# Attention and two gated layers on one core: the first pass's tokens rounded on VectorE instead of ScalarE

## What was changed

The seven roundings of pass 0 leave ScalarE's stream. VectorE does them instead, as copies of the same 128 x 768 elements, after the same units 6, 7 and 10 to 14 of its own stream. For that its loop over pairs of units, written before with registers, is written out unit by unit. The roundings of the later passes stay on ScalarE.

```diff
@@ -622,9 +622,7 @@
             def split_b(p, n):
 
                 m = B_ORDER[n]
-                if p == 0 and n < 2:
-                    act_e.wait_ge(x_first, 16)
-                if n == (2 if p == 0 else 0):
+                if n == 0:
                     act_e.wait_ge(x_in, 16 * (p + 1))
                 if n == 0:
                     if p >= 2:
@@ -650,10 +648,6 @@
             exps_full(1, 1)
             for u in range(1, UNITS - 1):
                 unit(u, u % 2)
-                if u in (6, 7):
-                    split_b(0, u - 6)
-                if u >= 10:
-                    split_b(0, u - 8)
             u = UNITS - 1
             unit(u, 1, after=False)
             take_full(u)
@@ -781,6 +775,17 @@
                 if before:
                     copy_pooled(u - 1)
                     combine(u - 1, h - 1 + par, pn)
+
+            def round_first(n):
+
+                m = B_ORDER[n]
+                if n < 2:
+                    dve.wait_ge(x_first, 16)
+                elif n == 2:
+                    dve.wait_ge(x_in, 16)
+                else:
+                    dve.wait_ge(t_sum, n - 2)
+                nc.vector.tensor_copy(b_mat[0][:, 0, m], b_source(m)).then_inc(b_hi, 1)
 
             def split_b(p, n):
 
@@ -879,11 +884,12 @@
             top_rest(0, 0)
             negate(0, True, 0)
             unit(0, 0, 0, before=False)
-            unit(1, 0, 1)
-            unit(2, 1, 0)
-            with dve.Fori(1, UNITS // 2 - 1) as h:
-                unit(2 * h + 1, h, 1)
-                unit(2 * h + 2, h + 1, 0)
+            for u in range(1, UNITS - 1):
+                unit(u, u // 2, u % 2)
+                if u in (6, 7):
+                    round_first(u - 6)
+                if u >= 10:
+                    round_first(u - 8)
             unit(UNITS - 1, UNITS // 2 - 1, 1, after=False)
 
             for F in range(STEPS):
```

## What the kernel has to compute

```python
def _attn_ref(q, k, v):                      # (4, 8, 576, 64) each
    # pooled attention: means of 4 neighbouring rows
    out_d = sm_attn(q_d, k_d, v_d)           # 144 x 144 per head
    out_up = np.repeat(out_d, 4, axis=2)
    # local attention: only |i - j| < 4
    scores = np.where(mask, scale * q @ k.T, -1e9)
    out_local = softmax(scores) @ v
    return out_up + out_local

def reference(...):
    x = attention, as (2304 tokens, 512)
    x = (sigmoid(x @ w_gate) * (x @ w_val)) @ w_out            # layer 1, d_ff 1536
    g = x @ w_gate2
    return (g * sigmoid(g) * (x @ w_val2)) @ w_out2            # layer 2
```

## Baseline

| | before |
|---|---|
| median of 3 runs, us | 959.1 (957.31 to 959.81) |
| profiled execution, us | 957.58 |
| its span, us | 955.8 |
| TensorE busy | 942.6 us (99%) |
| VectorE busy | 720.6 us (75%) |
| ScalarE busy | 338.0 us (35%) |
| GpSimd busy | 329.6 us (34%) |

### Its profile

The page is one execution under the profiler, slowest core; times in us unless marked ns, Lnnn a source line. Parts: engine busy times, 40 slices in busy tenths (PEclk is TensorE's granted clock), DMA queues, the critical chain, the costliest instruction groups (busy, mean ns, idle before and its releaser), DMA issues.

```text
span 955.8 us, 16404 instructions
## 1 busy us (share of the span) xinstructions
PE 942.6 (99%) x6014; PEld 910.0 (95%) x6014; DVE 720.6 (75%) x1220; ACT 338.0 (35%) x861; POOL 329.6 (34%) x298
## 2 busy tenths in 40 slices
PE   8999999999999999999999999999999999999998
PEld 5777789999999999999999999999999999999998
DVE  5988768677677677677777787887787887777776
ACT  7999945443121221121222343442222211111111
POOL 7577968997103000003002678883012000000000
PEclk9999999999999999999999999999999999999999
DMA  8687568866985555775553886667865555755552
GB/s 294 212 275 242 217 218 328 356 264 270 358 303 204 199 199 206 287 262 213 218 217 145 326 318 265 264 251 304 317 222 212 218 217 214 256 223 200 198 198 89
DMA packets 43609, 233.61 MB, mean 244 GB/s; under 512 B 4624, under 2 KB 5904, under 8 KB 34320
## 3 DMA queue, kind: packets, MB, share of 16 engines
q1 hardware_dynamic: 43536, 232.66, 65.5%
HBM read 161.86 MB, written 70.78 MB: 243 GB/s over the span
## 4 chain that ended last, share of the span: by engine, by line
PE 85%; ACT 12%; DMA 1%; DVE 1%; issue 1%; SPq 0%; DVEq 0%
PE ps L1061 18%; PE ps L1063 18%; PE ps L1062 18%; PE ps L1070 11%; PE ps L1072 10%; PE ps L1071 10%; ACT p_loc L553 5%; ACT p_pool L570 2%; ACT pt_loc L579 1%; ACT p_loc L563 1%; DMA x_raw<-activations 1%; ACT b_mat L634 1%; ACT pt_pool L590 1%; ACT pt_loc L585 0%; DMA consts<-in_constants 0%
## 5 line engine op out<-in xcount | busy, mean ns | idle before, releaser
L1061 PE MATMUL ps<-b_mat,a_mat 128*128 128x384 f32 x1008 | 338.4, 336 | 2.0 <-issue 1.1
L1062 PE MATMUL ps<-b_mat,a_mat 128*128 128x384 f32 x1008 | 337.5, 335 | 0.0
L1063 PE MATMUL ps<-b_mat,a_mat 128*128 128x384 f32 x1008 | 337.3, 335 | 0.0
L686 ACT ACTIVATE ps<-gate 128x768 f32<-128x768 f32 x72 | 58.8, 816 | 399.8 <-DVE gate L857 399.8
L1061 PEld LDWEIGHTS ps<-b_mat,a_mat 128*128 128x128 f32 x1008 | 189.6, 188 | 4.4 <-issue 2.4
L1070 PE MATMUL ps<-h_mat,o_mat 128*128 128x384 f32 x576 | 192.8, 335 | 0.2 <-DVE h_mat L799 0.2
L1072 PE MATMUL ps<-h_mat,o_mat 128*128 128x384 f32 x576 | 192.5, 334 | 0.0
L1071 PE MATMUL ps<-h_mat,o_mat 128*128 128x384 f32 x576 | 192.4, 334 | 0.0
L1063 PEld LDWEIGHTS ps<-b_mat,a_mat 128*128 128x128 f32 x1008 | 189.8, 188 | 0.0
L1062 PEld LDWEIGHTS ps<-b_mat,a_mat 128*128 128x128 f32 x1008 | 189.7, 188 | 0.0
L815 DVE TENSOR_TENSOR y_sum<-ps,y_sum 128x384 f32<-128x384 f32 x240 | 132.6, 553 | 65.0 <-PE ps L1072 65.0
(11 more groups left out here) (82 smaller groups left out, 1169.3 us busy)
## 6 DMA issues: line engine op xcount, KB each, us to landing
a_mat<-a_kept SPq DMA_DIRECT2D x48, 1792.0 KB, 7.3
a_kept<-a_mat SPq DMA_DIRECT2D x24, 1792.0 KB, 8.0
o_mat<-o_kept SPq DMA_DIRECT2D x48, 512.0 KB, 7.5
a_raw<-in_w_in SPq DMA_DIRECT2D x24, 512.0 KB, 3.6
o_kept<-o_mat SPq DMA_DIRECT2D x24, 512.0 KB, 3.9
qk_in<-in_qk_t SPq DMA_DIRECT2D x16, 576.0 KB, 5.5
x_raw<-activations SPq DMA_DIRECT2D x5, 1536.0 KB, 10.8
o_raw<-in_w_out SPq DMA_DIRECT2D x24, 256.0 KB, 3.0
```

The lines of the kernel that those rows point to most:

```text
L686: nc.scalar.activation(both, gate[:], ACT.Sigmoid).then_inc(sig_done, 1)
L1061: nc.tensor.matmul(dst, w[:, 0, :], x[:, 0, :], start=(c == 0), stop=False)
L1062: nc.tensor.matmul(dst, w[:, 0, :], x[:, 1, :], start=False, stop=False)
L1063: last = nc.tensor.matmul(dst, w[:, 1, :], x[:, 0, :], start=False, stop=(c == 1))
```

## Expected

During attention VectorE, with TensorE's scores and products between its steps, was to replace ScalarE as the limit. Gains of 0.73 + 1.0 + 0.4, about 2.1 us, gave 957.0 us against 959.1, range 954.2 to 960.0 us.

## Measured

Change in run time: +0.4%.

The kernel got slower: 964.85 us in the median of 20 runs (957.64 to 974.68), against 960.05 us (956.51 to 967.71, 20 runs) before; the ratio is 1.004, with a 95% interval of 1.0022 to 1.0058. Ratios here compare only executions at most 1.5% above the fastest of their kernel (the one of 974.68 us is left out), so that they differ a little from the quotient of the medians.

The account below looks back on a forecast made before the run.

Parts of the forecast that it names:

- strongest way to a slower kernel: Attention: beside busy GpSimd the copy takes 1.4 us or more, VectorE's turn 7.7 us; near 961 us; slower by over 0.3%: 0.11.
- Its own sum: Attention's seven copies: last gains 0.73 us, first of each series about 0.5, other four 0.1 each; together about 2.1 us.
- the price of a wait: Attention, copy beside busy GpSimd: 1.4 us or more per copy, six units losing 0.4 us each.
- VectorE becomes the limit, and most units keep little: Attention units with a copy: VectorE's turn about 7.2 us against ScalarE's new 6.57; four units gain 0.1 us each.
- writing out the pairs brings nothing by itself: VectorE's loop over pairs of units: unrolling gains nothing, since the loop's own steps don't limit.

## Afterwards

### Why the prediction was wrong

The main cause of the slowdown is one copy, the fourth of seven, behind unit 11 of attention (a unit is a batch and two heads; its turn is the time from its maxima to those of the next). In both traced executions of the changed kernel it waited 3 us and more for GpSimd, TensorE idled 2.93 and 3.33 us in consequence, and TensorE's clock fell to half (1.2 GHz) for 10 and 27 us. With the copy replaced by a sum with a zero held in PSUM, the kernel took 0.9966 of the time before; with this one copy put back into that kernel it took 1.0049.

That VectorE's copy can wait for GpSimd was the prediction's strongest way to a slower kernel, but with the wrong size. Its own sum priced every copy at 0.8 to 1.0 us. Its slower case counted 1.4 us or more for each copy and 0.4 us lost in each of six units, some 961 us in the end, and slower by over 0.3% had a chance of 0.11. In fact six copies took 0.55 to 0.94 us in the first trace, and one took 3.91 us (4.30 us in a second execution). The copy did not wait for one instruction of GpSimd only: in all four traces where the fourth copy waited it ended 0.41 to 0.42 us behind the first gap in GpSimd's stream. In that unit GpSimd ran sums, remainders and pooling back to back. With those sums and remainders cut to 16 of 384 columns the same copy took 1.35 us, and the kernel 0.9964 of the time before.

The Trainium skill, "SBUF — State Buffer", section "Who interferes with whom", says that a VectorE copy in a mode that uses two ports contends with GpSimd for one pair of them, that the first to issue holds the pair for its whole instruction and blocks the other, and that an operation outside those modes with at most one input in SBUF does not contend. The traces agree, though no row names the copy's mode: 0.55 us free, 3.91 us blocked, and 0.94 us in all seven roundings with the second operand in PSUM. That the wait lasted over several instructions of GpSimd is the trace's addition.

The step that failed is the price of a wait: the prediction gave a waiting copy some 1.4 us where one took 3.91 us, took every wait at its own length, and left out what a wait does to TensorE's clock. In the first trace the blocked unit is 3.3 us longer than a free one (9.93 against 6.61 us), but the next two, at half clock, lose 2.2 and 2.1 us more; in the second execution the two after the blocked one lost 2.3 and 5.2 us. In the kernel with one copy put back, one execution had a copy of 2.74 us and a full clock and took 954.87 us, while its nine others, at a mean clock of 0.982 to 0.995, took 961.77 us or more. Over all runs the mean granted clock was 0.991 to 0.992 with the change and 0.997 without it. An estimate from that: 0.0055 of 960 us is 5.3 us, if TensorE is the limit wherever its clock is low. That would be the larger part of what has to be explained, 4.8 us by which the medians differ and some 3.3 us of gain that they hide; the rest would be the wait itself.

The gain was there, and in the turns larger than forecast. Taking the rounding off ScalarE shortened a unit from 7.30 to about 6.6 us, since the free copy took 0.55 us and not the 0.8 to 1.0 us estimated from operations on PSUM; it fitted into VectorE's waits. So the step "VectorE becomes the limit, and most units keep little" was wrong: it put the gain at 2.1 us, and the two kernels without a long wait show 3.3 and 3.5 us (0.34% and 0.36% of 960.02 us). Their intervals, some 0.7 to 6.0 us, do not exclude 2.1 us by themselves; the turns decide. Even with the sum of 0.94 us, the price that the prediction had assumed, the turn was 6.98 us and not 7.2.

Right was that writing out the pairs brings nothing by itself: that alone took 0.9991 of the time before (0.9969 to 1.0013). The late start in the first trace (the second unit's maxima at 17.11 us against 13.01) does not explain the loss: with only the loop written out they started at 16.72 us, in a kernel as fast as before, and with one copy put back, and the loop written out too, at 12.87 us.

Open is how often the copy waits how long. In the traces its length depends on where in GpSimd's series it arrives; how much of the spread of the changed kernel's times, 957.64 to 974.68 us, comes from that is not shown, since the start differs too. The split of the loss between wait and clock is read from turns of single executions; no run held TensorE busy through the wait.

### What to carry to other kernels

Before work is moved to VectorE as a copy inside SBUF, look at GpSimd's timeline at that place: what counted here was not its share but the length of its series without a gap. A form with the second operand in PSUM cost 0.94 instead of 0.55 us and was faster by 0.8% of the kernel than the same kernel with one copy put back (0.9966 against 1.0049). And a wait that lets TensorE idle has to be priced with the slow stretch behind it, not by its own length.

### What the runs showed of the hardware

The copy of 128 x 768 float32 values inside SBUF took 0.55 us free and up to 4.30 us beside GpSimd. It was held over up to four GpSimd instructions in a row, and let in at the first gap, 0.08 us long in GpSimd's timeline. The sum with one operand in PSUM took 0.94 us beside a GpSimd that was as busy. TensorE's clock fell to half with an idle time of 2.93 us and with one of 3.33 us, and then stayed low for 10 and some 27 us although TensorE was busy nearly throughout; it stayed full behind one of 1.77 us. The length of a single idle time does not settle it: at the start of three executions the clock fell for 3.4 to 6.8 us where the longest idle time shortly before was 1.32 us, in two others it stayed full behind the same 1.32 us, and in the kernel before it fell for 3.4 us at the end of attention, where the longest was 0.77 us.
